# A dummy activation first on ScalarE, and a wait per bank ahead of the first scores

## The edit

`one` is a new column in SBUF (the padding behind it shrinks by one). VectorE sets it to 1.0 as its first instruction, and ScalarE applies Relu to it as its first instruction; nobody reads the result. TensorE's wait at the end of the bias stage asks for 34 moves in place of 36; unit 0 then waits for the 35th move between scores 0 and 1, and for the 36th between scores 2 and 3.

```diff
+LATE_STEPS = 2
...
+        self.one_set, self.warmed = sem("one_set"), sem("warmed")
...
+        self.one = sb("one", [P, 1])
-        sb("to_attention", [P, 199])
+        sb("to_attention", [P, 198])
...
         for s in range(STEPS_A):
             heads(s)
-        pe.wait_ge(self.moved, STEPS_A)
+        pe.wait_ge(self.moved, STEPS_A - LATE_STEPS)
+
+    def late_wait(self, pe, k):
+
+        pe.wait_ge(self.moved, STEPS_A - LATE_STEPS + k)
 
     def scalar(self, act):
+        act.wait_ge(self.one_set, 1)
+        act.activation(self.one[:], self.one[:], ACT.Relu).then_inc(self.warmed, 1)
         act.wait_ge(self.shift_made, 1)
...
+        dve.memset(self.one[:], 1.0).then_inc(self.one_set, 1)
         dve.memset(self.rest[:], 0.0).then_inc(self.rest_zeroed, 1)
...
-    def tensor_step(self, pe, keep, ak, u, p):
+    def tensor_step(self, pe, keep, ak, bias, u, p):
...
         if u < UNITS:
             score(2 * p)
+            if u == 0 and p < LATE_STEPS:
+                bias.late_wait(pe, p + 1)
             score(2 * p + 1)
```

More of the change, by code:

```diff
@@ L1681, in _ @@
                             mlp.hidden(pe, keep, weights, 0, p)
-                        attention.tensor_step(pe, keep, ak, u, p)
+                        attention.tensor_step(pe, keep, ak, bias, u, p)
                 mlp.tensor(pe, keep, weights)
```

## What the kernel has to compute

```python
B, H, S, D = 4, 8, 576, 64; hidden = 32
scores = scale * np.matmul(q, k.transpose(0, 1, 3, 2))
rel = pos[:, None] - pos[None, :]
x = (log1p(abs(rel)) / log1p(maximum(pos[:, None], 1.0)))[..., None]
bias = np.maximum(x @ w1 + b1, 0.0) @ w2                 # S x S x H
scores = scores + bias.transpose(2, 0, 1)[None]
attn = softmax(scores); attn_out = attn @ v
# behind it: MLP 512 -> 2048 -> 512 on 2304 tokens, then 8 experts with 4 slots each
```

## Baseline

| | |
|---|---|
| median of 3 runs | 812.97 us (811.91 to 814.25) |
| profiled execution's own time | 814.32 us |
| its span | 812.5 us |
| mean granted TensorE clock | 0.984 of full |
| TensorE matmul busy | 772.6 us (95% of the span) |
| VectorE busy | 463.9 us (57%) |
| ScalarE busy | 315.4 us (39%) |
| GpSimd busy | 178.1 us (22%) |

### One profiled run, no edit

How to read it: one execution, slowest core, us unless ns; L and a number is a source line. 1 busy time by engine, 2 the same in 40 slices (tenths; PEclk the granted TensorE clock), 3 DMA queues, 4 the chain that set the end, 5 groups by cost and what they waited for, 6 DMA issues and landing times. The chain is left out here.

```text
span 812.5 us, 13705 instructions
## 1 busy us (share of the span) xinstructions
PE 772.6 (95%) x5264; PEld 627.5 (77%) x5264; DVE 463.9 (57%) x956; ACT 315.4 (39%) x653; POOL 178.1 (22%) x112
## 2 busy tenths in 40 slices
PE   5879999999999999999999999999999999998976
PEld 2337878787877777899999999899999999985334
DVE  6997767767676776776533534444453353345233
ACT  7976565656565765433211211211121121123122
POOL 6785345534553350010100100100010000000000
PEclk9999999999999999999999999999999999999985
DMA  6899544236235301520100100010000007783998
GB/s 187 256 340 338 194 162 151 78 131 230 77 106 182 121 26 53 184 50 1 39 1 1 28 13 0 1 40 1 1 0 1 1 1 253 260 295 126 329 348 281
DMA packets 52480, 99.26 MB, mean 122 GB/s; under 512 B 6208, under 2 KB 22336, under 8 KB 50368
## 3 DMA queue, kind: packets, MB, share of 16 engines
q1 hardware_dynamic: 52416, 98.39, 36.3%
HBM read 82.97 MB, written 15.41 MB: 121 GB/s over the span
## 5 line engine op out<-in xcount | busy, mean ns | idle before, releaser
L1011 ACT ACTIVATE g_hi<-g 128x384 fp32r<-128x384 f32 x96 | 50.6, 527 | 303.0 <-DVE g L976 303.0
L972 DVE TENSOR_SCALAR neg<-h,alpha 128x384 f32<-128x384 f32 x96 | 59.3, 618 | 181.5 <-PE h L937 181.1
L843 ACT ACTIVATE prob<-prob,nmax 128x576 f32<-128x576 f32 x128 | 99.0, 773 | 92.9 <-DVE nmax L793 92.6
L793 DVE CUSTOM_DVE_ANT_0 prob<-scores,bias 128x576 f32<-128x576 f32 x128 | 91.6, 753 | 67.2 <-PE scores L721 53.5
L937 PE MATMUL h<-x_hi,w_in_hi 128*128 128x384 f32 x384 | 129.7, 338 | 0.0
L937 PE MATMUL h<-x_hi,w_in_lo 128*128 128x384 f32 x384 | 129.0, 336 | 0.0
L937 PE MATMUL h<-x_lo,w_in_hi 128*128 128x384 f32 x384 | 129.0, 336 | 0.0
L952 PE MATMUL y<-w_out_hi,g_hi 128*128 128x512 f32 x288 | 112.6, 391 | 0.0
L952 PE MATMUL y<-w_out_lo,g_hi 128*128 128x512 f32 x288 | 112.1, 389 | 0.0
L952 PE MATMUL y<-w_out_hi,g_lo 128*128 128x512 f32 x288 | 112.1, 389 | 0.0
L721 PE MATMUL scores<-k_hi,q_st 128*128 128x288 f32 x336 | 96.5, 311 | 3.1 <-DVE nmax L793 2.2
(11 more groups left out here) (155 smaller groups left out, 1240.5 us busy)
## 6 DMA issues: line engine op xcount, KB each, us to landing
expert_weights<-moe_w_dram SPq DMA_DIRECT2D x22, 1024.0 KB, 8.3
qk_raw<-qk_dram SPq DMA_DIRECT2D x16, 1184.0 KB, 5.9
expert_weights<-moe_w_dram SPq DMA_DIRECT2D x16, 512.0 KB, 9.1
bias_rows<-out_sb SPq DMA_DIRECT2D x24, 288.0 KB, 3.9
v<-v_dram SPq DMA_DIRECT2D x16, 320.0 KB, 2.9
bias<-bias_rows SPq DMA_DIRECT2D x16, 288.0 KB, 3.2
x_raw<-inverses SPq DMA_DIRECT2D x12, 384.0 KB, 5.1
out_dram<-xx SPq DMA_DIRECT2D x18, 256.0 KB, 3.2
```

The source lines that it names most:

```text
L793: dve.tensor_tensor_reduce(out=self.prob_of(s).rearrange("p (a b) -> p a b", a=2), in0=self.scores[n % 2][:, :, 0:HALF], in1=ak.bias[:, s] ...
L843: act.activation(self.prob_of(s), self.prob_of(s), ACT.Exp, bias=self.nmax[:, k:k + 1], scale=-1.0, accum_out=keep.total[:, u % 2, col:col ...
L972: dve.tensor_scalar(self.neg[n % 2][:], bank, 0.0, keep.alpha[:, f:f + 1], ALU.min, ALU.mult).then_inc(self.neg_made, 1)
L1011: act.activation(self.g_hi[n % 3][:], self.g[n % 2][:], ACT.Copy).then_inc(self.g_hi_made, 1)
```

## On the chip

The edit hardly moved the run time (-0.29%).

| | before | after |
|---|---|---|
| median | 814.93 us (22 runs) | 812.50 us (22 runs) |
| lowest to highest | 811.91 to 818.82 us | 808.89 to 816.64 us |
| ratio after / before | | 0.9971, 95% interval 0.9959 to 0.9983 |
| profiled execution's own time | 814.32 us | 814.53 us |
| span | 812.5 us | 812.8 us |

The kernel is 0.29% faster: 0.0029 x 814.93 = 2.4 us, with an interval from 1.4 to 3.3 us. The two profiled executions do not show it: the one of the changed kernel is among its slower ones, and its span is 0.3 us longer. So its rows show what the edit did, and also what can take the gain back in a single execution.

The account below looks back on a forecast made before the run. The prediction took VectorE to pace the bias stage and TensorE what follows; 1.28 us at the start plus 0.97 at the end made 2.25 us, giving 810.8 us, range 809.4 to 812.6.

Parts of the forecast that it names:

- within 0.3%: Whole kernel: a change of time of at most 0.3% (2.44 us), given a chance of 0.57.
- The start: Start of the bias stage: table load falls into ScalarE's idle time, so the whole stage moves forward by about 1.28 us.
- this risk: Start of the bias stage: TensorE's slow start may not shorten with the earlier start, losing part of the gain; no size.
- The end: End of the bias stage: first two scores run beside the last move and VectorE goes on right after, about 0.97 us.
- nothing later absorbs it: Behind the bias stage: TensorE is busy 247.43 of the next 255 us, so the shift should last.
- VectorE's work keeps its length: Bias stage: VectorE, busy 48.03 of 49.06 us, sets the pace unchanged, so the stage moves by about 1.28 us.
- the strongest way to the other side: Shift brings GpSimd's splits and stores against VectorE work, single operations costing over 2 us; about 815.5 us; slower given 0.05.

## Afterwards

### Why the prediction was right

**What made the time.** Two pieces of idle time on the path were taken out: ScalarE's table load of 1.28 us ahead of the first step, and 1.0 us between the last move of the bias stage and the first scores. The kernel became 2.4 us faster (ratio 0.9971, 0.9959 to 0.9983; a repetition gave 0.9970, 0.9957 to 0.9983). The forecast was 2.25 us, at 810.8 us from a median before of 812.97. The saving of 0.29% is within 0.3%, as was thought likeliest. Two things in this are luck. The median before was 2.0 us higher in the runs of the comparison (814.93), so that 812.5 is only just inside the range that ended at 812.6. And the forecast counted the start whole, while the traces show about half of its gain on the way: they account for 1.2 to 1.6 us (0.6 left of the start, 0.6 to 1.0 of the end), where 2.4 us was measured with an interval from 1.4; the fit at equal clock described below gives 1.7.

The distances below are from seven traces: one of the kernel before, two of the changed kernel, and one each of the changed kernel without the waits bank by bank, of it without the dummy activation, of it with extra matmuls ahead of TensorE's first step, and of the kernel before with ScalarE's start 4.1 us later.

**The start: 1.28 us forecast.** The distance from VectorE's product of the log table to TensorE's first step is 3.47 us with the load behind the product (two traces) and 2.19 us with the load first (three traces); the two with extra work ahead of the first step don't answer. So the size at TensorE's first step is exact. By the fourth move of VectorE about half of it is gone: that move starts 10.0 and 9.6 us behind the product with the load behind it, and 9.3, 9.0 and 9.3 us with the load first, 0.6 us less on the mean. The forecast named this risk and gave no number. The likely cause is that TensorE works at half pace at first (a group of four matmuls every 0.48 us in place of 0.24), in these five traces until 10.9 to 12.4 us whether it starts sooner or later, so that an earlier start is partly spent at half pace. One trace bears it out: with TensorE kept busy by matmuls from 2.9 us on, its first real matmul already ran at full pace and the fourth move started 7.9 us behind the product.

**The end: 0.97 us forecast.** The forecast gives no row for the 0.97; the rows have 0.99 us of idle time on TensorE and 1.01 on VectorE. From the end of the last move to unit 1 the traces have 12.98 and 12.97 us with the old wait (and 14.40 where the clock fell in that stretch), and 12.13, 12.37, 12.02 and 11.95 us with the waits bank by bank: 0.6 to 1.0 us. The 12.37 is of an execution in which VectorE waited 0.82 us for bias rows. The step was right in the traces: VectorE's idle time ahead of the first scores, 1.00 or 1.01 us in three traces with the old wait, is gone in all four with the new ones. With the dummy activation taken out of the changed kernel, the waits alone gave ratio 0.9986 (0.9971 to 1.0001).

**Does a shift last?** The forecast said that nothing later absorbs it, because TensorE is the pace of attention. From unit 1 to the first matmul of the experts all seven traces have 652.7 to 653.6 us, while unit 1 itself started between 69.96 and 78.05 us. With ScalarE's start delayed by 4.1 us the kernel took 3.3 us more (ratio 1.0040, 1.0026 to 1.0054), so a delay is not swallowed on the way. For an earlier start this is no proof, as the half that is gone by the fourth move shows.

**What was wrong in the picture.** The forecast held that VectorE's work keeps its length, so that the stage only moves. It does not keep it: from the fourth to the end of the last move the seven traces have

| falls of TensorE's clock to half in the stage | us |
|---|---|
| none | 45.8, 45.6 |
| one | 46.4, 46.4, 46.5 |
| two | 47.5, 47.3 |

Both executions with two falls also hold a VectorE operation of 3.1 us beside GpSimd's split, where the same one takes 2.2 in the five others. That is what the forecast named as the strongest way to the other side. It came, but at 0.8 us an execution and not as a slower kernel. Both are of kernels with the load first; a third trace with the load first has one fall, and the one with TensorE kept busy none. Seven executions are too few to say that the earlier start makes falls likelier, and the clocks of whole runs don't say so: the mean granted clock is 0.9858 over the 12 runs of the repetition and 0.9845 over the 30 of before beside them.

On the means the stage is 0.7 us longer with one fall and 1.7 us with two, of which the longer VectorE operation is 0.8; that is about as much as the effect. This is how the stage of the changed kernel's first trace lost its gain (814.32 and 814.53 us). The experts scatter more: from their first matmul to the end the seven executions took 84.5 to 88.9 us, and the longest, 88.9, was in the execution with the waits alone, at a granted clock of 0.84. So one pair of traces can't show a gain of 2.4 us at the end of the kernel.

Over whole runs the time follows the mean granted clock: in 30 runs of the kernel before the correlation is -0.85, and 0.001 more clock is 0.46 us less. A straight fit over the 102 runs of the experiments and of before beside them, with one slope for the clock and a constant for each chip, gives against before -1.2 us for the dummy activation alone, -0.3 for the waits alone, -1.7 for both and +3.7 for the delay, each within 0.5 or 0.6 us at 95%. The fit was made after the fact, and it takes out any part that the change itself has in the clock, so it is support and not proof. The gain of both together is shown by times. Of the dummy activation alone the plain ratio is 0.9987 (0.9970 to 1.0004), and only the fit tells it from nothing; of the waits alone only the traces show the 0.6 to 1.0 us, and the times (ratio 0.9971 to 1.0001) leave open how much of it reaches the end of the kernel.

### What to carry to other kernels

A table load stands where the first activation waits; a one-column activation that needs nothing but a memset moves it into the engine's idle time, and the first step comes sooner by the load's own duration (1.28 us here), if that engine is the last that the first step waits for. How much of that lasts depends on what follows: here 0.6 us was left at the fourth move, most likely because TensorE worked at half pace at first. Where two stages share PSUM, one wait for the last of the old users idles the engines on both sides (1.0 us each here); a wait for each bank removed it. For gains of some 0.3% read from the rows how long fixed distances are: product to first step and last move to first scores repeated to 0.01 us here, where the total scattered by nearly 1%. They show what an edit did in its place; whether that reaches the end only the times of many runs tell.

### What the runs showed of the hardware

- The first activation began 1.30 us after its table load did, and moving the load away gave 1.28 us. The Trainium skill (ScalarE: Activation LUTs, What ACT_TABLE_LOAD costs) adds a drain to the load and counts about 2.66 us for a switch of sets. If a first load counted as such a switch, the estimate for the start by that page would be 2.66 us; the traces show 1.28 for a first load with nothing under way.
- TensorE's first matmuls of a launch run at half pace while the granted clock reads 1.00: in the changed kernel the stretch from 8.60 us on, and four matmuls, the last of them of a later fall,

```profile
8.60:13.90 5.30, 5.30 (x61) 2.65 (x57) 3.81 (x6) 4.67 (x8) 2.84 (x5) 1.00 0.44 120
```

```profile
8.19 0.69 PE L509 MATMUL res<-vector_hid,params 128*32 128x288 f32 x1
...
12.03 0.57 PE L509 MATMUL res<-vector_hid,params 128*32 128x288 f32 x1
...
12.44 0.41 PE L509 MATMUL res<-vector_hid,params 128*32 128x288 f32 x1
...
37.18 0.69 PE L509 MATMUL res<-vector_hid,params 128*32 128x288 f32 x1
```

  Ahead of 12.03 each takes 0.66 to 0.69 us and a group of four starts every 0.48 us; from 12.44 on it is 0.41 and 0.24 us. In the later fall, where the column does show the lower level (0.57 over 36 to 40 us), a matmul takes 0.69 us and a group 0.48 us too, so at the start TensorE runs at the 1.2 GHz level, and only the durations show it. From the first step to the first matmul of 0.41 us it took 3.2 to 5.7 us in six executions, all but the one with extra matmuls.
- A VectorE operation that takes 0.51 us alone took 3.06 us when it started 0.01 us behind a GpSimd tensor_tensor of 2.76 us, and ended 0.31 us after it. The Trainium skill (SBUF — State Buffer, SBUF: two separate sides) says that a VectorE operation in a two-port mode and a GpSimd operation share a pair of ports as an exclusive lock, and that the one that comes second waits for the whole instruction of the other. No row tells the operation's mode, but its end agrees: 42.13 + 3.06 = 45.19 us against 42.12 + 2.76 = 44.88. In the trace of before it started 0.94 us behind GpSimd's and ended 0.32 us after it (42.29 + 2.25 = 44.54 against 41.35 + 2.87 = 44.22).
